# Behind two early tiles of a mixture of experts: an earlier gather, and half of expert 1's weight splits ahead of the expert loops

## The edit

The gather of tile 3 goes ahead of the two scatters of the early tiles. Pieces 0 to 3 of expert 1's weights (its W1) are split by ScalarE and VectorE around the copies of the second early tile, after the matmuls that read the last routing scratch (`rest_done`). Expert 0 is taken out of the loop over experts and splits only pieces 4 to 7 in its tile; the loop now covers experts 1 to 6.

```diff
@@ GpSimd
             gather(EARLY, EARLY + 1)
+            pool.wait_ge(xgT_done, EARLY + 1)
+            gather(EARLY + 1, EARLY + 2)
             pool.wait_ge(ids_ready, 1)
             total = pool.value_load(first_tile[0:1, E:E + 1], min_val=E + EARLY, max_val=MAX_TILES)
             for g in range(EARLY):
                 at_least(pool, y_stored, 16 * g)
-                scatter(g, EARLY + 2 + g, y_early[g])
+                scatter(g, EARLY + 3 + g, y_early[g])
                 pool.sem_inc(y_free, 1)
-            pool.wait_ge(xgT_done, EARLY + 1)
-            gather(EARLY + 1, 2 * EARLY + 2)
@@ ScalarE
             hT_high(1, 1)
+            act.wait_ge(rest_done, 1)
+            for n in range(2):
+                split_e(1, 1, n)
             xg_copy(EARLY)
             y_copy(1)
+            for n in range(2, KC):
+                split_e(1, 1, n)
...
-            def expert(e, par, last):
+            def expert(e, par, pieces):
...
-                tile(g0, [] if last else [(e + 1, 1 - par, n) for n in range(PIECES_E)])
+                tile(g0, [(e + 1, 1 - par, n) for n in pieces])
...
+            expert(0, 0, range(KC, PIECES_E))
             with act.Fori(0, E // 2 - 1) as ee:
-                expert(2 * ee, 0, False)
-                expert(2 * ee + 1, 1, False)
-            expert(E - 2, 0, False)
-            expert(E - 1, 1, True)
+                expert(2 * ee + 1, 1, range(PIECES_E))
+                expert(2 * ee + 2, 0, range(PIECES_E))
+            expert(E - 1, 1, range(0))
@@ VectorE (its expert() and loop change as ScalarE's)
             gates_by_slot()
             y_scale(0)
+            split_e(1, 1, 0)
             xg_copy(EARLY)
+            split_e(1, 1, 1)
             y_scale(1)
+            for n in range(2, KC):
+                split_e(1, 1, n)
```

## The program it belongs to

```python
x = attention(q, k, v)                       # 2304 tokens x 512
h = x @ w_in                                 # 512 -> 2048
x = (h * np.cos(h)) @ w_out                  # 2048 -> 512
logits = x @ w_gate                          # N=2304, E=8
expert_idx = np.argmax(logits, axis=1)
gate_w = softmax(logits)[np.arange(N), expert_idx]
for e in range(E):
    mask = expert_idx == e
    h = np.maximum(x[mask] @ w1[e], 0.0)     # 512 -> 1024
    out[mask] = gate_w[mask, None] * (h @ w2[e])   # 1024 -> 512
```

## Where the time went without the edit

| | us |
|---|---|
| time, median of 3 runs | 876.93 (876.12 to 877.05) |
| the profiled execution's own time | 878.92 |
| span of the profiled execution | 877.2 |
| TensorE (PE) busy | 835.4 (95%) |
| VectorE (DVE) busy | 544.0 (62%) |
| ScalarE (ACT) busy | 402.2 (46%) |
| GpSimd (POOL) busy | 330.8 (38%) |

### Its profile

One profiled execution on the slowest core, in us unless ns is written; L12 is line 12 of the kernel. 1 busy time (PEld: TensorE's weight loads), 2 busy tenths in 40 slices (PEclk: granted clock), 3 DMA queues, 4 the chain that ended last, 5 costly groups with the idle time before them and its releaser, 6 DMA issues.

```text
span 877.2 us, 16593 instructions
## 1 busy us (share of the span) xinstructions
PE 835.4 (95%) x5969; PEld 716.1 (82%) x5970; DVE 544.0 (62%) x850; ACT 402.2 (46%) x688; POOL 330.8 (38%) x448
## 2 busy tenths in 40 slices
PE   8889878999999999999999999998799999999996
PEld 6767767899999998999899999876588888888884
DVE  2898896986576566566656658874563452625621
ACT  4768665654333433434434434532454452635521
POOL 5888894433333324323333433502112111211221
PEclk6999899999999999999999999999799999999998
DMA  9999961410000000000000050061561643616110
GB/s 169 198 178 194 193 133 41 131 63 2 35 1 0 37 1 1 36 0 0 36 0 0 17 213 1 25 228 72 187 228 64 203 128 141 217 65 210 36 46 33
DMA packets 86724, 78.07 MB, mean 89 GB/s; under 512 B 64014, under 2 KB 64014, under 8 KB 86672
## 3 DMA queue, kind: packets, MB, share of 16 engines
q1 hardware_dynamic: 80544, 62.39, 26.2%
q0 software_dynamic: 3680, 11.02, 3.7%
q10 hardware_dynamic: 2448, 3.97, 1.6%
HBM read 67.91 MB, written 10.49 MB: 89 GB/s over the span
## 4 chain that ended last, share of the span: by engine, by line
PE 81%; DVE 12%; ACT 2%; issue 2%; DMA 1%; SPq 0%; POOL 0%; DVEq 0%; POOLq 0%
PE psum L1525 23%; PE psum L1627 13%; PE psum L1608 13%; PE psum L1510 8%; PE psum L1512 7%; PE psum L1511 7%; PE psum L1617 2%; PE psum L1543 2%; DVE probs L1031 1%; DVE sum_l L1035 1%; DVE max_l L1028 1%; PE psum L1601 1%; ACT probs L799 1%; DVE probs_d L1045 1%; PE psum L1537 1%
## 5 line engine op out<-in xcount | busy, mean ns | idle before, releaser
L1525 PE MATMUL psum<-w_out,g_hi 128*128 128x512 f32 x576 | 181.4, 396 | 0.0
L665 POOL TENSOR_SCALAR g_hi<-turns 128x384 fp32r<-128x384 f32 x96 | 53.6, 558 | 257.7 <-DVE turns L1162 257.7
L879 ACT ACTIVATE angle<-angle 128x384 f32<-128x384 f32 x96 | 50.4, 525 | 210.4 <-DVE angle L1157 210.4
L1510 PE MATMUL psum<-x_hi,w_in 128*128 128x384 f32 x384 | 132.3, 344 | 2.6 <-DVE turns L1162 1.5
L1512 PE MATMUL psum<-x_hi,w_in 128*128 128x384 f32 x384 | 129.9, 338 | 0.0
L1511 PE MATMUL psum<-x_lo,w_in 128*128 (+1 forms) x384 | 128.5, 335 | 0.0
L1525 PEld LDWEIGHTS psum<-w_out,g_hi 128*128 128x128 f32 x576 | 107.0, 188 | 18.1 <-POOL g_lo L667 0.4
L1608 PE MATMUL psum<-we,xg_hi 128*128 128x512 f32 x352 | 114.1, 405 | 5.8 <-DVE we L1068 5.8
L1627 PE MATMUL psum<-we,hT_hi 128*128 128x512 f32 x352 | 115.8, 410 | 0.1
L1525 PE MATMUL psum<-w_out,g_lo 128*128 128x512 f32 x288 | 113.7, 395 | 0.0
L1162 DVE TENSOR_TENSOR turns<-angle,psum 128x384 f32<-128x384 f32 x96 | 53.2, 554 | 96.6 <-ACT angle L881 95.4
(11 more groups left out here) (196 smaller groups left out, 1371.4 us busy)
## 6 DMA issues: line engine op xcount, KB each, us to landing
raw_x<-in_moe_w_dram SPq DMA_DIRECT2D x48, 512.0 KB, 4.9
raw<-in_moe_w_dram SPq DMA_DIRECT2D x16, 512.0 KB, 6.5
q_nat<-in_q_dram SPq DMA_DIRECT2D x32, 144.0 KB, 4.2
v_grp<-in_v_dram SPq DMA_DIRECT2D x16, 288.0 KB
x_rows<-x SPq DMA_DIRECT2D x18, 256.0 KB, 2.1
v_win<-in_v_dram SPq DMA_DIRECT2D x64, 70.0 KB
k_nat<-in_k_dram SPq DMA_DIRECT2D x30, 144.0 KB, 4.6
raw<-in_moe_w_out_dram SPq DMA_DIRECT2D x6, 512.0 KB, 3.5
```

Of the source, the lines that this page charges most:

```text
L665: pool.tensor_scalar(g_hi[r][:, :], turns[r][:, :], 1.0, 1.0, ALU.mult, ALU.mult).then_inc(ghi_done, 1)
L879: act.activation(angle[r][:, :], angle[r][:, :], ACT.Abs).then_inc(act_step, 1)
L1510: pe.matmul(ps_h[r][:, 0:BT], w_in[:, 0, k, cut], hi, start=k == 0, stop=False)
L1525: ins = pe.matmul(ps_acc[t][:, :], g[r][:, cut], w_out[:, f, a, :], start=f == 0 and g is g_hi and a == 0, stop=f == FC - 1 and g is g_lo)
```

## A guess before measuring

The prediction took TensorE as the bound, standing still twice around tiles 2 and 3. A surplus of 14.9 us less 0.3 and 0.9 gave 13.7 us off 876.9, so 863.2 us, range 861.7 to 866.5.

## Timing with the edit

Run time went down by 1.4%.

The changed kernel takes 863.78 us (median of 4 runs, 862.47 to 866.63) against 876.7 us before (median of 4 runs, 876.12 to 877.05). The medians differ by 12.9 us. The ratio is 0.9857, with a 95% interval of 0.9837 to 0.9877, which is 12.5 us (10.8 to 14.3), or 1.4%, faster. The spans of the two profiled executions differ by 877.2 - 864.9 = 12.3 us.

A forecast was written before the change was run, and what follows sets the result against it.

The forecast's parts named there:

- Two separate waits: TensorE stands still 3.7 us in tile 3's turn and 5.8 us before expert 1's first tile; both were to go.
- The slow matmuls: Matmuls running slowly after each wait, the rest of the 14.9 us surplus in tiles 2 and 3, go with the waits.
- The surcharge: Time for slow matmuls behind the two waits before tile 4: 5.4 us of the 14.9 us surplus.
- The gather is in time: Tile 3's gather, issued near 603.1, lands near 608, ahead of the turn due at about 609.5.
- What stays: Costs left in the two tiles: 0.3 us of wait for splits and 0.9 us of small waits, 1.2 us in all.
- the last splits: The four unmoved pieces of expert 1 end at about tile 2's end, near 616.1; 0.3 us of wait kept.
- loop registers: VectorE and ScalarE read these after the moved splits, about 1 us; with late relu, 0.9 us charged in tile 2.
- the scatters come some 3 us later, which nothing needs: Early tiles' scatters, now behind tile 3's gather, come some 3 us later; no cost was charged.
- the adverse case: Late tile 2 copies, gather colliding with expert 2's loads, both waits staying: about 879 us; slower by over 0.2% given 0.02.

## Review

### Why the prediction was right

The measured time, 863.78 us, lies 0.6 us from the forecast of 863.2 and inside its range of 861.7 to 866.5. The gain was forecast at 13.7 us and came out as 12.9 us between the medians, 12.5 by the ratio (10.8 to 14.3) and 12.4 in the traces: the mechanism was right, the size about 1 us too large. Part of the closeness in time is luck, since the four runs of the changed kernel spread over 4.2 us.

The main cause: before the change TensorE stood still twice in tiles 2 and 3, 3.7 us for a gather issued behind two scatters and 5.8 us for the low parts of expert 1's weights, and its clock was at 1.2 GHz for 5 and 4 us afterwards. The change removed the first wait, cut the second to 0.6 us, and in both tiles the granted clock stayed at 1.00 (2.4 GHz). From tile 2's first matmul to tile 4's it took 39.86 us before and 27.44 us after; that 12.42 us is the whole gain.

- **Two separate waits, no shared one.** The forecast counted both in full. With the gather moved alone the kernel took 872.6 us (ratio 0.9954) and the wait for the splits was still 5.8 us. With the four splits moved alone it took 872.1 us (ratio 0.9936) and that wait was gone. In the traces, over the stretch from the turn of tile 2's rows to tile 4's first matmul, the halves give 5.9 and 6.25 us, together 12.1, and the whole change 12.4. The splits alone, with expert 2's loads held until the gather had landed, give 7.6 us, and the whole change, with those loads held until the early scatters had landed, 13.6: again the sum of the halves, 13.5. In the kernel's time the halves give 4.0 and 5.6 us against 12.5; the intervals are too wide to test the sum there.
- **The slow matmuls go with the waits.** Before the change the two tiles took 39.86 us, 14.9 us more than two steady tiles of 12.5 us. The forecast took what the two waits leave of that, 5.4 us, for matmuls that run slowly after a standstill. With the old order kept and both waits filled with small matmuls the kernel was 0.57% faster (ratio 0.9943, 4.5 us in the trace), and the granted clock after each wait was 1.00 instead of 0.50. So of the 12.4 us about a third is clock. The surcharge is not the same each time: behind the same wait of 5.8 us the clock stayed at 0.50 for about 4 us in the kernel before and for at least 5.75 us with the gather moved alone.
- **The gather is in time.** Forecast: issued near 603.1, landed near 608, ahead of a turn at 609.5. Measured: issued at 603.65, landed 4.8 us later, near 608.5, turn at 610.00 without a wait, with the whole tile 0.45 us later.
- **What stays was sized too low, and put in the wrong place.** The forecast left 0.3 us for the last splits and 0.9 us for loop registers that ScalarE and VectorE read in tile 2, 1.2 us in all. The two tiles kept 27.44 - 25.0 = 2.4 us over the 12.5 us apiece of the steady tiles behind them. Tile 2 shows no wait of TensorE before its end: its relu starts 3.10 us after the first matmul, against 3.08 before, so the register reads were hidden there. The last splits cost a wait of 0.6 us. And a wait of 0.9 us stood in tile 3, which the forecast had ruled out with "the scatters come some 3 us later, which nothing needs". That is the step that failed. VectorE may not scale tile 2's output before both early scatters have landed, and waited 4.3 us for the second; behind that the register reads, 1.0 us, were hidden no more. Without this collision, with the loads held, the two tiles took 630.43 - 604.18 = 26.25 us, 1.25 us more than the steady 25.0, where the forecast had left 1.2: its total was right for the work it knew of, by luck, since 0.9 of it was meant for the register reads in tile 2.
- **Why the scatter was late.** The early splits free raw buffers at 602.7 to 607.8 us, so expert 2's loads run beside the first early scatter, which then took 7.6 us instead of 2.7, and the second took 5.3. With those loads held until both scatters had landed, the scatters took 3.2 to 3.4 us, the wait in tile 3 was gone and the stretch 1.2 us shorter. The kernel's time, 865.6 us at a ratio of 0.9853 (0.9804 to 0.9902), does not tell it from the changed kernel, so the 1.2 us rest on one trace of each. The forecast named this collision only for the gather, as part of the adverse case. It did reach the gather, which landed in 4.8 us against 3.4 with the loads held, but that had 1.5 us to spare; the scatters came late enough to hold up VectorE, which cost about 1 us, not the gain.

What stays open: of the 2.4 us that the two tiles keep, tile 2 has 617.34 - 603.88 - 12.5 = 1.0 us and tile 3 has 631.32 - 617.34 - 12.5 = 1.5 us, but the listed waits are 0.6 and 0.9 us. The other 0.9 us lie beside those waits, and no run takes them apart. Nor is it shown why the early scatters took 3.2 to 3.4 us, and not 2.7, in the changed kernel with the loads held.

### What to carry to other kernels

Price a wait of TensorE with what follows it: here 9.5 us of waiting cost a further 4.5 us through matmuls at half the clock, and one run with the waits left in place and filled with matmuls measured that part. When work is moved earlier, look up which buffers it frees and what the load queue then starts, and lay that against the latency-bound transfers of the same microseconds. And before a transfer is called needed by nothing, follow its semaphore to every engine that waits for it, also where the buffers differ, and to what stands behind that wait in the engine's program order. Here a signal that `y` is free was tied to scatters that do not read `y`; untying it was not tried.

### What the runs showed of the hardware

**Bulk loads stretch small indirect transfers from another queue.** A 256 KB scatter took 2.7 us before the change with no load beside it, 5.3 and 7.6 us in the changed kernel beside loads of 512 KB pieces, and 4.5 and 5.7 us with the splits moved alone. With the loads held until the scatters had landed it was 2.7 us with the splits moved alone and 3.2 to 3.4 us in the changed kernel. The gather of tile 3 landed in 5.55 us when the held loads were released beside it and in 3.43 us when they were released after it. In the changed kernel the DMA engines were busy for 0.94 of the 7.5 us in which the first scatter was under way:

```profile
606.00:613.50 7.50, 7.50 (x40) 6.13 (x39) 5.09 (x7) 5.24 (x9) 1.61 (x1) 1.00 0.94 318
```

The Trainium skill, page "DMA: Bandwidth & Descriptors", section "Issuing engines are not separate DMA queues", says that transfers from the scalar, sync and gpsimd queues run on the same 16 DMA engines and interleave; these runs agree.

**GpSimd's small copies wait for VectorE.** A copy of 128x1 numbers takes 0.18 to 0.20 us, but when it starts while VectorE subtracts two SBUF tensors it ends within 0.1 us of the end of that instruction: in these runs it then took 0.23 us (started near the end) to 1.12 us (started near the beginning). With the splits alone and the loads held for the gather:

```profile
606.32 1.23 DVE L1076 TENSOR_TENSOR we<-raw,we 128x1024 fp32r<-128x1024 f32 x1 [0.72 <-ACT we L830]
606.47 1.11 POOL L731 COPY idx_g<-id_g 128x1 int32<-128x1 int32 x1
```

The copy ends at 607.58, the subtraction at 607.55. The Trainium skill, page "SBUF — State Buffer", section "Who interferes with whom", states that a VectorE instruction with two SBUF inputs contends with a GpSimd instruction that reads SBUF; the trace agrees, and the copy is blocked to the end of the instruction, not slowed in proportion. In this kernel it delays each index copy it meets, and so a gather or a scatter, by up to 0.9 us. The subtraction is not the only such instruction: with the gather moved alone a copy took 0.44 us and ended at 602.80, with VectorE's scaling of `y_early`, 602.27 to 602.76, which has one SBUF tensor and a column of scales as input.
